# Batch 0's tokens loaded alone on 96 rows, and batch 1's first stage put behind the inverse chunks

### What does this kernel compute?

```python
def _attn_ref(x, filt_r, filt_i):            # x (2, 3008, 256), filt (1505, 256)
    X = np.fft.rfft(x, axis=1)
    F = (filt_r + 1j * filt_i)[None, :, :]
    return np.fft.irfft(X * F, n=x.shape[1], axis=1).astype(np.float32)

def _moe_ref(x, w_gate, w_val, w_out):       # 6016 tokens, 256 -> 1536 -> 256
    gate = 1.0 / (1.0 + np.exp(-(x @ w_gate)))
    return (gate * (x @ w_val) @ w_out).astype(np.float32)

def _moe2_ref(x, w_in, w_out):               # 6016 tokens, 256 -> 2048 -> 256
    h = x @ w_in
    g = h * (1.0 / (1.0 + np.exp(-1.702 * h)))
    return (g @ w_out).astype(np.float32)

def reference(**kwargs):
    ...
    x = attn_out.reshape(B * S, D)
    x = _moe_ref(x=x, **moe_kwargs)
    return _moe2_ref(x=x, **moe2_kwargs)
```

### What was edited?

Batch 0's tokens alone are loaded at the start, on 96 partitions instead of 128 (two blocks of 48 rows instead of 64), and batch 1's tokens are loaded in eight pieces of their own behind the first weights. All sixteen A chunks of batch 1 now stand behind stage C; ScalarE evacuates the even ones and VectorE the odd ones (before, VectorE evacuated the last six). The rows of the matrices and of the scratch in DRAM are ordered anew, so that one DMA takes both halves where two did; the scratch of C is split at frequency 18 into two tensors, and each read-back for stage D is two DMAs, one of each part. For the first tiles, the first part (frequencies 0 to 17) is stored and read back by the SP queue before the last part, which the ACT queue stores and reads back. The early stores take 24 rows of n1 instead of 22. Two filler products stand ahead of stage D instead of four, and the weights of steps 2 and 3 are loaded behind the read-back.

```diff
-ROWS = 64
+ROWS = 48
...
-GAP1, GAP2 = 10, 6
...
-C_PIECES = [(0, 6), (6, 10), (10, 14), (14, 18), (18, 22), (22, 24)]
+C_PIECES = [(0, 6), (6, 10), (10, 14), (14, 18), (18, 24)]
...
-EARLY = 22
+D_PARTS = [(0, MAIN), (MAIN, K2)]
+EARLY = 24
...
         def a_bank(a):
-            late = a - A_CHUNKS - GAP1
+            late = a - A_CHUNKS
             return pre[:, a % 4, :] if late < 0 else pre[:, late % 3, :]
...
-        x_rows = x_in.rearrange("g p w (b c) -> (g p w) b c", b=BATCH).rearrange("(p r s) b c -> p r s b c", p=X_PIECES, s=NH // X_PIECES)
+        x_rows = x_in.rearrange("g p w (b c) -> (g p w) b c", b=BATCH)[0:2 * ROWS * NH, :, :].rearrange(
+            "(p r s) b c -> p r s b c", p=X_PIECES, s=NH // X_PIECES)
+
+        def a_rows(b, i0, i1):
+            return a_dram[b, :, :, :, :].rearrange("k r (h i) c -> (k r h) i c", h=2)[:, i0:i1, :]
+
+        def c_rows(b, part, n0, n1):
+            return c_dram[part][b, n0:n1, :, :, :].rearrange("n r k c -> (n r) k c")
+
+        def d_pieces(t):
+
+            i0, n = d_rows(t)
+            found = []
+            for part, (k0, k1) in enumerate(D_PARTS):
+                rows = c_dram[part][t // TILES_B, :, :, :, :].rearrange("(i h) r k c -> (h r k) i c", h=2)
+                found.append((d_in[4 * k0:4 * k1, 0:n, :], rows[:, i0:i0 + n, :]))
+            return found
...
         def _(sp):
-            def load_x(p):
+            def load_x(b, p):
                 n = NH // X_PIECES
-                sp.dma_start(x_fg[:, p * n:(p + 1) * n, :, :],
-                             x_rows[p, :, :, :, :]).then_inc(x_loaded[p], 16)
+                sp.dma_start(x_fg[0:2 * ROWS, b, p * n:(p + 1) * n, :],
+                             x_rows[p, :, :, b, :]).then_inc(x_loaded[b][p], 16)
...
                 sp.wait_ge(a_evac, 2 * (p + 1))
-                for h in range(2):
-                    sp.dma_start(a_dram[0, :, h * NH + p * n:h * NH + (p + 1) * n, :],
-                                 a_fg[h * SLOTS:(h + 1) * SLOTS, p * n:(p + 1) * n, :]).then_inc(a_stored, 16)
-
-            def store_a1(i0, i1):
-                for h in range(2):
-                    sp.dma_start(a_dram[1, :, h * NH + i0:h * NH + i1, :],
-                                 x_fg[h * SLOTS:(h + 1) * SLOTS, i0:i1, 0, :]).then_inc(a1_stored, 16)
+                sp.dma_start(a_rows(0, p * n, (p + 1) * n),
+                             a_fg[0:2 * SLOTS, p * n:(p + 1) * n, :]).then_inc(a_stored, 16)
             def spectrum_rows(b, k0, k1):
-                return a_dram[b, :, :, :].rearrange("(k r) n c -> (r n) k c", r=2)[:, k0:k1, :]
+                return a_dram[b, :, :, :, :].rearrange("k r n c -> (r n) k c")[:, k0:k1, :]
...
                 sp.wait_ge(c_evac, k1 // 2)
-                for r in range(2 if k1 < K2 else 1):
-                    sp.dma_start(c_dram[0, 0:EARLY, r * K2 + k0:r * K2 + k1, :],
-                                 spectrum(k0, k1)[r * M1:r * M1 + EARLY, :, :]).then_inc(c0_stored, 16)
-
-            def store_c_rest():
-                for r in range(2):
-                    for k0, k1 in ((0, MAIN), (MAIN, K2)):
-                        sp.dma_start(c_dram[0, EARLY:M1, r * K2 + k0:r * K2 + k1, :],
-                                     spectrum(k0, k1)[r * M1 + EARLY:(r + 1) * M1, :, :]).then_inc(c_stored, 16)
+                sp.dma_start(c_rows(0, 0, 0, EARLY)[:, k0:k1, :],
+                             spectrum(k0, k1)[0:2 * EARLY, :, :]).then_inc(c0_stored, 16)
             def load_d(t):
-                if t >= 2:
-                    sp.wait_ge(d_done, KD * t)
-                i0, n = d_rows(t)
-                for h in range(2 if t else 1):
-                    sp.dma_start(d_in[h * SLOTS:(h + 1) * SLOTS, 0:n, :],
-                                 c_dram[t // TILES_B, :, :, :].rearrange("(i h) s c -> h s i c", h=2)
-                                 [h, :, i0:i0 + n, :]).then_inc(d_loaded, 16)
+                sp.wait_ge(d_done, KD * t)
+                for dst, src in d_pieces(t):
+                    sp.dma_start(dst, src).then_inc(d_loaded, 16)
...
+                if n in (2, 3):
+                    sp.wait_ge(cross_ready, 2 * BC_CHUNKS)
                 if n >= UP_RING:
...
                 load_up(n)
-            for p in range(len(C_PIECES) - 1):
-                store_c_early(p)
-            sp.wait_ge(cross_ready, 2 * BC_CHUNKS)
+            for p in range(X_PIECES):
+                load_x(1, p)
+                if p in (0, 2, 3, 4):
+                    store_c_early((0, None, 1, 2, 3)[p])
+            sp.wait_ge(c0_stored, 64)
+            dst, src = d_pieces(0)[0]
+            sp.dma_start(dst, src).then_inc(d_loaded, 16)
+            sp.wait_ge(d_loaded, 32)
             for n in range(2, UP_RING):
...
             load_down(0)
-            store_c_early(len(C_PIECES) - 1)
-            sp.wait_ge(c0_stored, 32 * len(C_PIECES))
-            load_d(0)
-            sp.wait_ge(d_loaded, 32)
             for n in range(2):
...
                 i0 = part * NH // 4
-                for h in range(2):
-                    pool.dma_start(a_dram[1, :, h * NH + i0:h * NH + i0 + NH // 4, :],
-                                   x_fg[h * SLOTS:(h + 1) * SLOTS, i0:i0 + NH // 4, 0, :]
-                                   ).then_inc(a1_late_stored if part == 3 else a1_stored, 16)
-
-            for n in range(UP_RING):
+                pool.dma_start(a_rows(1, i0, i0 + NH // 4),
+                               x_fg[0:2 * SLOTS, 0, i0:i0 + NH // 4, :]).then_inc(a1_stored, 16)
+
+            for n in range(2):
                 sums_of_w(n)
             pool.wait_ge(d_loaded, 32)
-            for r in range(2):
-                for k0, k1 in ((0, MAIN), (MAIN, K2)):
-                    pool.dma_start(c_dram[0, EARLY:M1, r * K2 + k0:r * K2 + k1, :],
-                                   spectrum(k0, k1)[r * M1 + EARLY:(r + 1) * M1, :, :]).then_inc(c_stored, 16)
-            pool.wait_ge(a_evac, A_CHUNKS + GAP1)
-            pool.wait_ge(late_evac, GAP2)
+            for part, (k0, k1) in enumerate(D_PARTS):
+                pool.dma_start(c_rows(0, part, EARLY, M1),
+                               spectrum(k0, k1)[2 * EARLY:P, :, :]).then_inc(c_stored, 16)
+            for n in range(2, UP_RING):
+                sums_of_w(n)
+            pool.wait_ge(even_evac, A_CHUNKS // 2)
+            pool.wait_ge(odd_evac, A_CHUNKS // 2)
             store_a1(3)
...
-            for a in range(A_CHUNKS + GAP1):
+            for a in range(A_CHUNKS):
                 evac_a(a)
...
                     evac_c(j - C_LAG)
-            k0 = C_PIECES[-1][0]
+            k0, k1 = C_PIECES[-1]
             act.wait_ge(c_evac, BC_CHUNKS)
-            act.dma_start(c_dram[0, 0:EARLY, K2 + k0:2 * K2, :],
-                          spectrum(k0, K2)[M1:M1 + EARLY, :, :]).then_inc(c0_stored, 16)
-            act.wait_ge(c0_stored, 32 * len(C_PIECES))
-            n = d_rows(0)[1]
-            act.dma_start(d_in[SLOTS:2 * SLOTS, 0:n, :],
-                          c_dram[0, :, :, :].rearrange("(i h) s c -> h s i c", h=2)[1, :, 0:n, :]
-                          ).then_inc(d_loaded, 16)
-            for n in range(2):
-                high_of_w(n)
+            act.dma_start(c_rows(0, 1, 0, EARLY), spectrum(k0, k1)[0:2 * EARLY, :, :]).then_inc(c0_last_stored, 16)
+            for a in range(A_CHUNKS, A_CHUNKS + 8, 2):
+                evac_even(a)
+            act.wait_ge(c0_last_stored, 16)
+            dst, src = d_pieces(0)[1]
+            act.dma_start(dst, src).then_inc(d_loaded, 16)
+            evac_even(A_CHUNKS + 8)
+            high_of_w(0)
+            for a in range(A_CHUNKS + 10, 2 * A_CHUNKS, 2):
+                evac_even(a)
+            high_of_w(1)
...
                 cross(j)
-            for a in range(A_CHUNKS + GAP1, 2 * A_CHUNKS):
-                late_evac_a(a)
-            for n in range(2):
-                low_of_w(n)
+            for a in range(A_CHUNKS + 1, A_CHUNKS + 11, 2):
+                evac_odd(a)
+            low_of_w(0)
+            for a in range(A_CHUNKS + 11, 2 * A_CHUNKS, 2):
+                evac_odd(a)
+            low_of_w(1)
...
             def stage_a(a):
-                late = a - A_CHUNKS - GAP1
-                piece = a % A_CHUNKS // 2
-                if a < A_CHUNKS:
-                    pe.wait_ge(x_loaded[piece], 16)
+                b, late = a // A_CHUNKS, a - A_CHUNKS
+                pe.wait_ge(x_loaded[b][a % A_CHUNKS // 2], 16)
                 if late < 0 and a >= 4:
...
                 if late == 0:
-                    pe.wait_ge(a_evac, A_CHUNKS + GAP1)
+                    pe.wait_ge(a_evac, A_CHUNKS)
                     pe.wait_ge(cross_ready, 2 * BC_CHUNKS)
                 if late >= 3:
-                    pe.wait_ge(late_evac, late - 2)
+                    pe.wait_ge((even_evac, odd_evac)[(late - 3) % 2], (late - 3) // 2 + 1)
                 i = 2 * (a % A_CHUNKS)
```

(82 more changed lines are left out.)

### What did one profiled run look like?

One profiled execution on the slowest core, in us unless ns is written; L12 is line 12 of the kernel. 1 busy time (PEld: TensorE's weight loads), 2 busy tenths in 40 slices (PEclk: granted clock), 3 DMA queues, 4 the chain that ended last, 5 costly groups with the idle time before them and its releaser, 6 DMA issues.

```text
span 1180.6 us, 15259 instructions
## 1 busy us (share of the span) xinstructions
PE 1146.6 (97%) x5030; PEld 924.2 (78%) x5030; DVE 749.2 (63%) x1195; ACT 680.2 (58%) x1205; POOL 72.4 (6%) x118
## 2 busy tenths in 40 slices
PE   7888899999999999999999999999999999999998
PEld 2355777878887888888888888888888888888887
DVE  0546567777778777657565557565657566667665
ACT  4625456656766665656655556555556555556655
POOL 0441310001210000000000000000000000000000
PEclk9978999999999999999999999999999999999999
DMA  9976857556555765543455443555343554434530
GB/s 374 365 213 220 268 189 263 205 177 205 201 174 219 244 226 200 165 148 120 172 189 178 147 144 133 187 174 182 130 151 119 180 190 161 138 139 147 183 116 34
DMA packets 64058, 217.51 MB, mean 184 GB/s; under 512 B 6300, under 2 KB 25116, under 8 KB 62872
## 3 DMA queue, kind: packets, MB, share of 16 engines
q1 hardware_dynamic: 60587, 205.29, 50.3%
q0 software_dynamic: 2528, 10.39, 2.8%
q10 hardware_dynamic: 865, 0.86, 0.3%
HBM read 172.08 MB, written 44.43 MB: 183 GB/s over the span
## 4 chain that ended last, share of the span: by engine, by line
PE 82%; DMA 8%; DVE 4%; ACT 2%; SPq 2%; issue 2%; POOL 1%; DVEq 0%; ACTq 0%; POOLq 0%
PE pre L1399 15%; PE pre L1401 15%; PE pre L1400 15%; PE acc L1399 12%; PE acc L1401 11%; PE acc L1400 11%; DMA d_in<-c_scratch 3%; PE pre L1371 2%; DMA x_fg<-x_dram 2%; DMA ups_raw<-w_dram 2%; DMA b_main<-a_scratch 1%; PE acc L1371 1%; DVE sig L1229 1%; DVE ring L1235 1%; DVE h_d L1215 0%
## 5 line engine op out<-in xcount | busy, mean ns | idle before, releaser
L1399 PE MATMUL pre<-area,ups 128*128 128x512 f32 (+1 forms) x840 | 329.8, 393 | 9.9 <-ACT pre L967 6.0
L1400 PE MATMUL pre<-area,ups 128*128 128x512 f32 (+1 forms) x840 | 326.3, 388 | 0.0
L1401 PE MATMUL pre<-area,ups 128*128 128x512 f32 (+1 forms) x840 | 326.1, 388 | 0.0
L1000 ACT CAST ring<-sig 128x512 fp32r<-128x512 f32 (+1 forms) x336 | 205.0, 612 | 193.2 <-DVE sig L1229 193.2
L1399 PE MATMUL acc<-ring,downs 128*128 128x512 f32 (+1 forms) x672 | 260.4, 388 | 2.8 <-DVE ring L1235 2.5
L1401 PE MATMUL acc<-ring,downs 128*128 128x512 f32 (+1 forms) x672 | 259.4, 386 | 0.0
L1400 PE MATMUL acc<-ring,downs 128*128 128x512 f32 (+1 forms) x672 | 259.2, 386 | 0.0
L1205 DVE TENSOR_TENSOR pre<-pre,p_sb 128x512 f32<-128x512 f32 (+1 forms) x120 | 82.6, 688 | 231.9 <-PE pre L1401 227.4
L1235 DVE TENSOR_TENSOR ring<-sig,ring 128x512 fp32r<-128x512 f32 (+1 forms) x336 | 224.3, 676 | 6.9 <-ACT ring L1000 0.2
L1399 PEld LDWEIGHTS pre<-area,ups 128*128 128x128 f32 x840 | 158.8, 189 | 47.6 <-ACT pre L967 7.7
L1229 DVE TENSOR_TENSOR sig<-sig,pre 128x512 f32<-128x512 f32 (+1 forms) x252 | 167.4, 672 | 40.1 <-ACT sig L990 33.6
(11 more groups left out here) (94 smaller groups left out, 655.5 us busy)
## 6 DMA issues: line engine op xcount, KB each, us to landing
ups<-up_scratch SPq DMA_DIRECT2D x100, 896.0 KB, 4.6
downs<-down_scratch SPq DMA_DIRECT2D x70, 512.0 KB, 5.2
up_scratch<-ups SPq DMA_DIRECT2D x20, 896.0 KB, 5.6
x_fg<-x_dram SPq DMA_DIRECT2D x8, 1024.0 KB, 12.6
down_scratch<-downs SPq DMA_DIRECT2D x14, 512.0 KB, 3.8
filt_bg<-filt_dram SPq DMA_DIRECT2D x12, 512.0 KB, 6.5
ups_raw<-w_dram SPq DMA_DIRECT2D x20, 256.0 KB, 4.2
d_in<-c_scratch SPq DMA_DIRECT2D x16, 288.0 KB, 6.2
```

Of the source, the lines that this page charges most:

```text
L1000: nc.scalar.copy(ring(q, pos)[0][:, 0:w], sig[:, pos, 0:w]).then_inc(gh_ready, 1)
L1399: nc.tensor.matmul(dst, wh, h, start=start, stop=False, skip_group_check=onto)
L1400: nc.tensor.matmul(dst, wh, l, start=False, stop=False, skip_group_check=onto)
L1401: return nc.tensor.matmul(dst, wl, h, start=False, stop=stop, skip_group_check=onto)
```

### How fast was the old version?

| | before |
|---|---|
| median of 3 runs | 1184.82 us (1182.72 to 1187.12) |
| profiled execution | 1182.44 us, its span 1180.6 us |
| mean granted clock | 0.988 |
| TensorE matmul (PE) busy | 1146.6 us (97%) |
| VectorE (DVE) busy | 749.2 us (63%) |
| ScalarE (ACT) busy | 680.2 us (58%) |
| GpSimd (POOL) busy | 72.4 us (6%) |
| chain that ended last | PE 82%, DMA 8%, DVE 4%, ACT 2% |

### What happened to the run time?

Change in run time: -1.0%.

| | before | after |
|---|---|---|
| median | 1185.12 us (1182.72 to 1187.12, 4 runs) | 1172.16 us (1170.91 to 1174.08, 4 runs) |
| ratio to before, 95% interval | 1 | 0.9900 (0.9883 to 0.9917) |
| span of the profiled execution | 1180.6 us | 1168.9 us |
| mean granted clock in it | 0.988 | 0.994 |
| chain that ended last | PE 82%, DMA 8% | PE 88%, DMA 3% |

The "before" here has one run more than the table ahead. By the medians the kernel became 13 us faster (1.1%; 1.0% by the ratio). The first fence is TensorE's timeline of the kernel after (start us, us, line, operation, idle before and its releaser).

A forecast was written before the change was run, and what follows sets the result against it. The prediction took a single thread of work to bound the kernel up to the first large products, then TensorE, 97% busy. Its terms, 7.5 - 4.6 + 7 = about 10 us gained, gave 1175 us, range 1168 to 1183.

The forecast's parts named there:

- The front: Load through batch 0's stage A: its end moves from near 28.0 to 20.6 us, a gain of 7.5 us.
- the sum: Whole kernel: 7.5 - 4.6 + 7 = about 10 us gained, carried to the end by the weight-building steps behind D.
- The load's own speed: Load at the start: 3.1 MB at 419 GB/s all landed near 11 us, then TensorE sets the pace.
- Sixteen chunks behind C: Between C and D: sixteen chunks instead of six, D starts 16.4 us behind C instead of 11.8, 4.6 us lost.
- the read-back would no longer be seen: Ahead of stage D: the shorter read-back is no longer in sight behind the sixteen chunks; no separate size.
- The clock: Stage D and first products: TensorE comes to D busy; about 5 and some 3 us back, given as 7 us.
- The strongest counter-case: C and sixteen chunks: half clock, chunks take 28 us, D some 7 us later than before, about 1191 us.

### Why was the prediction right?

The main cause of the 13 us is that batch 0's tokens come alone. The first load of b was issued at 24.71 us instead of 33.16, stage C ended 9.0 us earlier, and with the old load put back into the changed kernel the time was 1184.15 us, ratio 1.0002 (0.9984 to 1.0021) to the kernel before. What else the change does, the sixteen chunks behind C and the clock kept through D, adds up to nothing that can be told from zero (the interval is 1.9 us faster to 2.5 us slower); in the traces it was 1.8 us at the MLP's second step.

- **The front, forecast 7.5 us: 8.5 at the first load of b, 9.0 at the end of C.** Right in direction, and near in size partly by luck, since two errors went opposite ways. The forecast had batch 0's stage A end near 28.0 because it took four chunks to follow the last piece of the load; a piece holds two, and the last copy ended at 27.0, now at 21.6. That is 5.4 us, 2.1 less than forecast. The other 3.1 were not in the sum: a's stores had been queued behind the load and landed 6.2 us after the last copy, now 3.1. The Trainium skill says in "DMA: Bandwidth & Descriptors", section "Two DMAs through the same engine are not ordered", that descriptors of one queue on one engine start in order. The trace agrees with it: the stores took a median of 10.4 us to land behind the 8.4 MB, and 4.0 now.
- **The load's own speed, forecast 419 GB/s and all landed near 11 us: 274 GB/s, until about 14 us.** Wrong, and without effect, since TensorE took 14.2 us for its sixteen chunks, near the 13.9 of the other sixteen behind C. That 96 rows are slow is shown by both batches on 96 rows: 6.3 MB fed the last chunks at 28.26 us, where 8.4 MB on 128 rows had fed them at 24.38. With batch 0 alone on 128 rows, 4.2 MB came at 383 GB/s and b's loads 0.5 us later than with 96. So the smaller number of rows brought half a microsecond at the front; the medians (1175.79 us on 128 rows, 1172.16 on 96) cannot settle more, as the intervals overlap and the runs differ in the clock. The gain is that batch 1's tokens are not in the way.
- **Sixteen chunks behind C, forecast a loss of 4.6 us: 4.8.** Stage D starts 16.6 us behind C's end instead of 11.8. The forecast that the read-back would no longer be seen also held: with the first part's read-back held until everything was stored, D still started 16.56 us behind C's end. No run keeps the chunks in their old place under the new load, so the 4.8 us is read from the traces.
- **The clock, forecast 7 us: 6.9 in the traces.** Stage D went from 10.25 to 5.45 us, and from the first large product behind D to step 0's first output product it was 18.5 us (77.42 to 95.91) instead of 20.6 (86.43 to 107.02). With TensorE made to wait 5 us ahead of D, the clock was 0.50 in D, D took 10.44 us, and the kernel took 1181.11 us, 9.0 more; 7.3 of that had arisen by step 1, of which 2.0 are D's later start.
- **That the clock's time is simply added, as the sum did, holds in the new order and not in the old.** With two more fillers in the kernel before, D ran at the full clock (5.55 us) and the time stayed at 1185.71 us: the next weights took 9.60 us from issue to landing instead of 6.23 and landed only 0.5 us earlier, and step 1 waited 6.66 us for them. In the changed kernel they took 5.72 us and landed 11.0 us earlier than before. The earlier front is not what made the room: with the old load put back the weights took 6.60 us, and step 1 came 1.8 us earlier than before the change although D had started 5.3 us later. In the new order the read-back that starts this loading has landed before D starts (69.8 us against 72.1; with the old load 74.6 against 81.6), in the old order, with two more fillers, only as D starts (both at 75.8). That this is the reason no run tests by itself. The forecast did not ask for this condition, so that its terms could be added is partly luck.
- **The strongest counter-case, half the clock through C and the chunks: it fell, but not there.** The clock went to 0.54 in the gap from 24 to 29 us and the first four chunks of B took 6.41 us; from 38 to 43 us it was 1.00, and the sixteen chunks took 13.90. From the first B to C's end it was 26.4 us, and 26.6 before, where B's first three chunks had run slowly too (4.66 us, a clock of 0.66 from 38 to 43 us). What these chunks are worth at the full clock no run shows. The forecast's price for this case was also low by its own terms: with C's end 7.5 us earlier, and 28 + 2.3 us behind it in place of 11.8, D starts some 11 us later than before, not 7.

B's first chunks in the kernel before, and the window of the kernel after in which the clock is back:

```profile
38.03 4.66 PE L1340 MATMUL acc<-b_main,mats 128*128 128x512 f32 x6 [3.07 <-DMA b_main<-a_scratch]
```

```profile
38.00:43.00 5.00, 5.00 (x12) 2.03 (x12) 4.39 (x11) 4.66 (x10) 4.12 (x4) 1.00 1.04 406
```

From step 1 on the two kernels run alike: 11.1 us apart there, 11.7 at the end of the spans. The rest to 13 us in the medians lies within the spread of the runs (four runs of each within 3 to 4.5 us).

### What carries over to other kernels?

Ahead of a long serial start, load only what the first stage needs, and look at what stands behind a load in the same queue: a store that waits there delays the next stage too (here 3.1 of 8.5 us). Work that only fills a gap (here ten chunks of the other batch) can be moved onto the critical path if it keeps TensorE busy up to a stage that suffers from a low clock (here 4.8 us lost and 6.9 won back); but ask first whether the next limit, here the loading of weights, leaves room, else the clock's gain ends in a wait.

### What did the runs show of the hardware?

Loads onto 96 partitions ran at 256 to 274 GB/s with the DMA engines' share between 0.99 and 1.10, in runs of 8 KB and of 1 KB alike; onto 128 partitions at 419 to 429 (8 KB) and 383 (1 KB, from 8 to 12 us). The low rate is one of loads: behind the load, a's stores from 96 partitions, 4 KB of each, ran at 407 GB/s. The Trainium skill's "SBUF — State Buffer", section "Door 1: The DMA port swizzle", says that partitions 0 to 63 reach only one half of the 16 ports and 64 to 127 the other. An estimate by that page: two thirds of the bytes through eight ports at its 218 GB/s gives 327 GB/s in all; the measured rate is lower still, and the measurement decides. The window of the stores in the changed kernel:

```profile
14.00:18.00 4.00, 4.00 (x11) 1.56 (x10) 0.00 (x0) 2.77 (x5) 0.00 (x0) 1.00 1.04 407
```

The clock fell to its lower level, 1.2 GHz, behind some waits of TensorE and not behind others of like length. At the same stage D near 150 us it held after 1.55 us (changed kernel), 2.14 us (TensorE made to wait ahead of the first D) and 2.46 us (old load put back), and fell after 1.86 us (first part's read-back held) and 2.05 us (batch 0 alone on 128 rows). The loss up to the next stage D was 3.2 us in both of these, and the runs of one kernel differ in the clock: with batch 0 alone on 128 rows they lay between 1170.3 us, at a mean clock of 0.997, and 1180.6 us, at 0.990. A difference of 4 us between two variants is not evidence on the edit before the clock of both traces has been compared. The line of the kernel with the old load put back:

```profile
158.76 1.53 PE L1381 MATMUL pre<-mats,d_in 96*128 96x62 f32 x12 [2.46 <-DMA d_in<-c_scratch]
```
